# Another order of a head's steps in the attention of a chained attention and two-layer kernel

## The chip, the cores and the metric

The kernel runs on one core of a Trainium2 chip. The core has TensorE (PE; its weight loads are listed as PEld), VectorE (DVE), ScalarE (ACT), GpSimd (POOL) and SyncE (SP, whose queue issues the DMAs). Each engine works through its own list of instructions in order and waits on semaphores that the others raise. The metric is the time of one execution on the device in microseconds, as the median of several runs. Beside it there is one profiled execution with a trace of every instruction.

## The reference

The inputs are q, k, v of 4 batches, 8 heads, 576 tokens and 64 columns each, and a row s of 576 numbers for each head. All arithmetic is float32.

```
scores = q @ k^T / 8
cum    = cumsum(max(s, 0))
bias   = min(-(cum[query] - cum[key]), 0)
attn   = softmax(causal(scores + bias))
x      = attn @ v                        # heads side by side: 4 x 576 x 512
xn     = (x - mean) / sqrt(var + 1e-6) * g_ln
x1     = x + max(xn @ w_ch1, 0) @ w_ch2
u      = x1 + (mixing of the tokens with U @ V)
out    = u + max(u @ w_ch1', 0) @ w_ch2'
```

## The kernel before

The kernel has two phases. First come the 32 heads of the attention, one after another; then the two layers with their matrix products, which the change leaves alone. Between them the first input of the layers is normalised and transposed while the last heads are under way.

To keep float32 accuracy on TensorE, each operand of a product is split into a rounded part (hi) and a remainder (lo), and three or two products are added up. GpSimd splits q, k and v of each head (split_scores, split_values), ScalarE and VectorE split the probabilities.

A head has 576 queries in five tiles (0 to 4) of 128, the last of 64. The mask is causal, so tile i has only the keys up to its own end: 128, 256, 384, 512 and 576 columns. For each tile the steps are, in the order in which they depend on one another:

- scores (TensorE, L611 and L613): products of queries with rounded keys and with their remainders, and the mask. Tiles 0 to 3 use the two banks of ps_s in turn, tile 4 uses ps_acc.
- bias_and_max (VectorE, L1055): adds the cumulative sums cum_b, writes prob and the row's extreme to neg_max. The first tile of a head waits for the load of cum_b (c_loaded).
- exponential (ScalarE, L862): in place in prob.
- transpose_probs (TensorE, L622): one 128x128 transpose for each block of keys (64x64 results for tile 4), into one of three banks in turn. It waits for the exponential and for the low copy of the tile three places before, which had the same bank.
- probs_high (ScalarE, L867) and probs_low (VectorE, L1062): the rounded part and the remainder of the transposed probabilities, into pt_hi and pt_lo.

When a head has all its pt_hi and pt_lo, its product with the values follows inside the next head's steps: times_values in two parts (TensorE, L642 to L644), part 0 for the first 64 queries and part 1 for the other 512, both through one bank, ps_x. out_copy (ScalarE, L877) copies each part to ot. transpose_out (TensorE, L652) turns it back into the same ps_x. invert_sums and out_scale (VectorE, L1070, L1072, L1079) divide by the row sums and write x_head. Part 0 of the next head waits for that x_head, since it overwrites ps_x. So in the steps of one head, written as `m, p`, three heads meet: its own tiles 2 to 4, tiles 0 and 1 of the head after, and the product of the head before (`before(m, p)`, `after(m, p)`).

The order of these steps is written out by hand, in a function head_alone for each engine; nothing plans it. The heads 2 to 29 run in a loop, two in each turn; the first two and the last two stand outside it with small differences: in the last but one VectorE normalises the first input of the layers (`not more and not final`), and in the last one ScalarE and VectorE split the first weights (`final`).

GpSimd's work for a head is in a fixed order too: split_values of the head, which waits until part 1 of the head before has been multiplied (ot_done), then split_scores of the head after next, then a piece of the splitting of the layers' second weights. SyncE issues for a head, in this order, the loads of the next values (which wait for split_values), of q and k three heads on, of cum_b two heads on (which waits until the head's own biases are done), and the store of x_head:

```python
if exists(u + 1):
    load_v(u + 1)
if exists(u + 3):
    load_qk(u + 3, 1 - p)
if exists(u + 2):
    load_sums(u + 2, p)
if not first:
    store_head(*before(m, p))
```

Of the kernel before, what the change touches and what calls it, by code (L numbers as in the profile page):

```python
# [15 lines left out]
QT = -(-S // P)  # L16
# [81 lines left out]
def chain_kernel(nc, q, k, v, s, g_ln, wa1, wa2, U, V, wb1, wb2, out):  # L98
    ctx = ExitStack()
    with ctx:  # L100
# [129 lines left out]
        pt_done, pt_hi_done, pt_lo_done = sem("pt_done"), sem("pt_hi_done"), sem("pt_lo_done")  # L230
# [75 lines left out]
        def before(m, p):  # L306
            return (m, 0) if p else (m - 1, 1)

        def after(m, p):
            return (m + 1, 0) if p else (m, 1)  # L310
# [283 lines left out]
        def _(pe):  # L594
# [4 lines left out]
            def scores(m, p, i):  # L599

                u = 2 * m + p
                q2, k_hi, k_lo = qk_his[p][:, 0], qk_his[p][:, 1], k_los[p]
                if i == 0:
                    pe.wait_ge(qk_lo_done, 2 * u + 2)

                wait(pe, biased_done, QT * u + (i - 2 if i < 2 else i - 1 if i < QT - 1 else 0))
                for lo, hi, bank in score_parts(i):

                    diag = i * P < hi
                    for n, kk in enumerate((k_hi, k_lo)):  # L610
                        last = nc.tensor.matmul(bank, q2[:, i * P:(i + 1) * P], kk[:, lo:hi], start=(n == 0), stop=(n == 1 and not diag))  # L611
                    if diag:
                        last = nc.tensor.matmul(bank[:, i * P - lo:hi - lo], ident_b[:], mask_b[:, 0:hi - i * P], start=False, stop=True)  # L613
                last.then_inc(scores_done, 1)

            def transpose_probs(m, p, i):
                u = 2 * m + p

                waits_apart(pe, (exp_done, QT * u + i + 1), (pt_lo_done, QT * u + i + 1 - tiles_since(p, i)))
                r, bank = rows(i), pt_bank(p, i)  # L620
                for c in range(i + 1):
                    last = nc.tensor.transpose(bank[:, c * r:(c + 1) * r], prob_of(i)[0][0:r, c * P:(c + 1) * P], ident[0:r, 0:r])  # L622
                last.then_inc(pt_done, 1)

            def times_values(m, p, a):

                u = 2 * m + p
                if a == 0:
                    pe.wait_ge(pt_lo_done, QT * u + QT)
                    pe.wait_ge(v_split, u + 1)  # L630

                    wait(pe, x_head_done, u)
                else:

                    pe.wait_ge(ot_copied, 2 * u + 1)
                begin, end = PARTS[a:a + 2]
                tiles = -(-end // P)
                for c in range(tiles):
                    lo, hi = max(c * P, begin), end
                    bank = ps_x[0:DV, lo - begin:end - begin]  # L640
                    high, low = (pt[:, c * ROW + lo:c * ROW + hi] for pt in (pt_his[p], pt_los[p]))
                    nc.tensor.matmul(bank, v2[:, c, 0], high, start=(c == 0), stop=False)  # L642
                    nc.tensor.matmul(bank, v2[:, c, 0], low, start=False, stop=False)  # L643
                    last = nc.tensor.matmul(bank, v2[:, c, 1], high, start=False, stop=(c == tiles - 1))  # L644
                last.then_inc(ot_done, 1)
# [8 lines left out]

            def head_alone(m, p, first=False, more=True, final=False):
                scores(m, p, 2)
                if not first:
                    times_values(*before(m, p), 0)
                transpose_probs(m, p, 0)
                scores(m, p, 3)  # L660
                transpose_probs(m, p, 1)
                scores(m, p, 4)
                if not first:
                    times_values(*before(m, p), 1)
                transpose_probs(m, p, 2)
                if not final:
                    scores(*after(m, p), 0)
                transpose_probs(m, p, 3)
                if not first:
                    transpose_out(*before(m, p))  # L670
                transpose_probs(m, p, 4)
                if not final:
                    scores(*after(m, p), 1)

            def up_plain(g):

# [174 lines left out]
        def _(act):  # L851
# [6 lines left out]
            def exponential(m, p, i):  # L858
                u, w = 2 * m + p, width(i)
                at, least = prob_of(i)  # L860
                act.wait_ge(biased_done, QT * u + i + 1)
                nc.scalar.activation(at[:, 0:w], at[:, 0:w], ACT.Exp, bias=least, scale=-1.0).then_inc(exp_done, 1)  # L862

            def probs_high(m, p, i):
                act.wait_ge(pt_done, QT * (2 * m + p) + i + 1)
                r = rows(i)
                nc.scalar.activation(pt_of_queries(pt_his[p], i),  # L867
                                     pt_bank(p, i)[:, 0:(i + 1) * r].rearrange("p (c r) -> p c r", r=r), ACT.Copy)\
                    .then_inc(pt_hi_done, 1)

            def out_copy(m, p, a):
                u = 2 * m + p
                act.wait_ge(ot_done, 2 * u + a + 1)
                if a == 0:

                    wait(act, ox_done, u)
                nc.scalar.activation(ot[:, PARTS[a]:PARTS[a + 1]], ps_x[0:DV, 0:PARTS[a + 1] - PARTS[a]], ACT.Copy).then_inc(ot_copied, 1)  # L877

            def head_alone(m, p, first=False, more=True, final=False):
                probs_high(m, p, 0)  # L880
                if not first:
                    out_copy(*before(m, p), 0)
                exponential(m, p, 2)
                probs_high(m, p, 1)
                exponential(m, p, 3)
                if not first:
                    out_copy(*before(m, p), 1)
                probs_high(m, p, 2)
                if final:
                    weights_high(0)  # L890
                probs_high(m, p, 3)
                exponential(m, p, 4)
                if final:
                    for t in range(2):
                        scale_input(0, 0, t)
                if not final:
                    exponential(*after(m, p), 0)
                probs_high(m, p, 4)
                if not final:
                    exponential(*after(m, p), 1)  # L900

            def scale_input(n, half, t):
                act.wait_ge(centred_done, rows_before(n) + 2 * half + t + 1)
# [3 lines left out]
            def weights_high(g, part=0):  # L907

                a = g % 2
                if not form(g):  # L910
                    if part == 0:
                        act.wait_ge(raw_loaded[a], 16 * (g // 2 + 1))
                        wait(act, y1_done, g - 1)
                        nc.scalar.activation(w1_plain(a)[:, 0], raw[:, a], ACT.Copy).then_inc(w1_hi_a_done, 1)
                    return
                to, src, n = w1_form(a), w1_form(a, w1_f), formed(g + 1)
                if part == 0:
                    act.wait_ge(sums_a_done, n)
                    nc.scalar.activation(to[:, I6:I7 + 1, 0], src[:, I6:I7 + 1, 1], ACT.Copy)
                    nc.scalar.activation(to[:, I1, 0], raw[:, a, 0:2, 0:P], ACT.Copy).then_inc(w1_hi_a_done, 1)  # L920
                else:
                    act.wait_ge(sums_b_done, n)
                    nc.scalar.activation(to[:, I3, 0], src[:, I3, 1], ACT.Copy)
                    nc.scalar.activation(to[:, I2:I4 + 1, 0], raw[:, a, 2:4].rearrange("p c (j n) -> p j c n", j=2), ACT.Copy)\
                        .then_inc(w1_hi_b_done, 1)
# [100 lines left out]
        def _(dve):  # L1026
# [55 lines left out]
            def head_alone(m, p, first=False, more=True, final=False):  # L1082
                bias_and_max(m, p, 2)
                probs_low(m, p, 0)
                bias_and_max(m, p, 3)
                probs_low(m, p, 1)
                bias_and_max(m, p, 4)
                probs_low(m, p, 2)
                if not more and not final:
                    dve.wait_ge(gain_loaded, 16)  # L1090
                    normalise(0, 0)
                if final:
                    weights_low(0)
                if not final:
                    bias_and_max(*after(m, p), 0)
                probs_low(m, p, 3)
                if not first:
                    invert_sums(*before(m, p))
                    out_scale(*before(m, p))
                probs_low(m, p, 4)  # L1100
                if not final:
                    bias_and_max(*after(m, p), 1)

            def normalise(n, half):

# [195 lines left out]
```

## Time and profile before

| | |
|---|---|
| median of 3 runs | 1125.46 us (1124.86 to 1128.21) |
| profiled execution | 1126.14 us, of which span from first to last instruction 1124.4 us |
| mean granted clock of TensorE in the span | 0.974 |
| TensorE (PE) busy | 1056.5 us, 94% of the span |
| VectorE, ScalarE, GpSimd busy | 744.6, 493.6, 449.3 us |

In a row of the time line the first number is the start in us from the span's start, the second the duration; several alike in a row are merged (x5). What stands in brackets is the idle time of the engine before it and what the profile takes to have ended it. A wait for several semaphores is put down to the one that the profile saw last, which need not be the one that mattered.

### The profile page before, as it was taken

To read this page: it belongs to the slowest core of one execution; us is meant where nothing else is said; L and a number is where in the kernel's file an instruction comes from. 1 tells how busy PE (TensorE), PEld (TensorE's weight loads), DVE (VectorE), ACT (ScalarE), POOL (GpSimd) and SP (SyncE) were. 2 spreads that over 40 slices of the span, in tenths; PEclk is the share of its full clock that TensorE was granted. 3 is DMA by queue.
4 is the path that set the end of the run, shared out by engine and by line. 5 is a ranking of instruction groups with operands and counts; after the bars stand their busy time and mean duration, and the time that the engine had idled before them with its cause. 6 is when DMAs were issued, how large, how long until landed. Compare 5 with 4: busy or idle time off the path is not lost.

```text
span 1124.4 us, 19788 instructions
## 1 busy us (share of the span) xinstructions
PE 1056.5 (94%) x6776; PEld 918.4 (82%) x6776; DVE 744.6 (66%) x1543; ACT 493.6 (44%) x977; POOL 449.3 (40%) x473
## 2 busy tenths in 40 slices
PE   5888888888798999999999999999999999999998
PEld 4666666667587888899889888889888988988887
DVE  4666666666557867867857867885865766765533
ACT  4565656566434444434344433643423433423321
POOL 6776767667204533333323323332332323332100
PEclk9899989899799999999999999999999999999999
DMA  6654444455152222231222253342142223233131
GB/s 220 202 144 142 130 126 139 131 144 167 54 152 76 79 91 76 75 113 58 94 94 75 76 171 111 119 145 94 57 128 98 75 82 125 75 95 110 59 124 46
DMA packets 117860, 122.90 MB, mean 109 GB/s; under 512 B 44000, under 2 KB 84960, under 8 KB 117792
## 3 DMA queue, kind: packets, MB, share of 16 engines
q1 hardware_dynamic: 117792, 121.99, 34.8%
q8 instruction: 43, 0.70, 0.3%
q14 instruction: 25, 0.20, 0.1%
HBM read 103.01 MB, written 18.95 MB: 108 GB/s over the span
## 4 chain that ended last, share of the span: by engine, by line
PE 84%; DVE 7%; ACT 5%; issue 2%; DMA 1%; POOL 0%; DVEq 0%; SPq 0%; POOLq 0%; ACTq 0%
PE ps_up L706 9%; PE ps_up L708 9%; PE ps_up L707 9%; PE ps_acc L753 6%; PE ps_acc L752 6%; PE ps_acc L754 6%; PE ps_s L753 5%; PE ps_s L752 5%; PE ps_s L754 5%; DVE pt_lo L1062 3%; PE ps_x L642 3%; PE ps_up L622 3%; PE ps_s L611 2%; PE ps_x L643 2%; PE ps_x L644 2%; ACT pt_hi L867 2%
## 5 line engine op out<-in xcount | busy, mean ns | idle before, releaser
L706 PE MATMUL ps_up<-z,w 128*128 128x256 f32 x896 | 255.4, 285 | 5.0 <-DVE z L1159 3.8
L708 PE MATMUL ps_up<-z,w 128*128 128x256 f32 x896 | 254.0, 284 | 0.0
L707 PE MATMUL ps_up<-z,w 128*128 128x256 f32 x896 | 254.0, 283 | 0.0
L546 POOL TENSOR_TENSOR w_f<-raw 128x256 f32<-128x256 f32 x64 | 66.2, 1034 | 408.9 <-DMA raw<-in_moe_w_ch 402.1
L706 PEld LDWEIGHTS ps_up<-z,w 128*128 128x128 f32 x896 | 171.7, 192 | 11.6 <-DVE z L1159 4.3
L707 PEld LDWEIGHTS ps_up<-z,w 128*128 128x128 f32 x896 | 171.9, 192 | 5.0
L708 PEld LDWEIGHTS ps_up<-z,w 128*128 128x128 f32 x896 | 172.3, 192 | 0.0
L752 PE MATMUL ps_acc<-w_hi,h 128*128 128x512 f32 x320 | 126.9, 397 | 2.1 <-DVE x_res L1185 2.1
L753 PE MATMUL ps_acc<-w_lo,h 128*128 128x512 f32 x320 | 126.8, 396 | 0.0
L754 PE MATMUL ps_acc<-w_hi,h 128*128 128x512 f32 x320 | 126.1, 394 | 0.0
L862 ACT ACTIVATE prob<-prob,neg_max 128x128 f32<-128x128 f32 (+4 forms) x160 | 92.9, 600 | 45.4 <-DVE neg_max L1055 44.2
L1018 ACT ACTIVATE h<-cs 128x768 fp32r<-128x768 f32 x64 | 54.1, 846 | 130.0 <-DVE cs L1265 130.0
L1267 DVE SCALAR_TENSOR_TENSOR h<-cs,h 128x768 fp32r<-128x768 f32 x64 | 67.7, 1058 | 58.3 <-ACT h L1018 58.3
L753 PE MATMUL ps_s<-w_lo,h 128*128 128x512 f32 x256 | 101.4, 396 | 0.0
L752 PE MATMUL ps_s<-w_hi,h 128*128 128x512 f32 x256 | 101.3, 396 | 0.0
L754 PE MATMUL ps_s<-w_hi,h 128*128 128x512 f32 x256 | 101.0, 394 | 0.0
L1016 ACT ACTIVATE h<-ps_up 128x256 fp32r<-128x256 f32 x64 | 24.5, 383 | 167.8 <-PE ps_up L708 167.7
L622 PE MATMUL ps_up<-ident_f,prob 128*128 128x128 f32 (+1 forms) x352 | 56.4, 272 | 37.3 <-DVE pt_lo L1062 34.2
L1062 DVE TENSOR_TENSOR pt_lo<-ps_up,pt_hi 128x256 fp32r<-128x256 f32 (+4 forms) x112 | 53.9, 481 | 44.9 <-ACT pt_hi L867 44.2
L1006 ACT ACTIVATE sp<-ps_up 128x256 f32<-128x256 f32 x64 | 24.4, 382 | 113.3 <-PE ps_up L708 113.1
L1055 DVE CUSTOM_DVE_ANT_0 prob<-ps_s,cum_b 128x128 f32<-128x128 f32 (+3 forms) x128 | 60.9, 486 | 17.9 <-PE ps_s L613 14.8
L754 PEld LDWEIGHTS ps_acc<-w_hi,h 128*128 128x128 f32 x320 | 60.0, 187 | 14.5
(161 smaller groups left out, 2549.0 us busy)
## 6 DMA issues: line engine op xcount, KB each, us to landing
raw<-in_moe_w_ch SPq DMA_DIRECT2D x80, 512.0 KB, 3.6
qk_raw<-in_q SPq DMA_DIRECT2D x32, 288.0 KB, 2.8
qk_raw<-in_k SPq DMA_DIRECT2D x32, 288.0 KB, 3.2
cum_b<-cum_dram SPq DMA_DIRECT2D x32, 288.0 KB, 4.1
x_in<-x_dram SPq DMA_DIRECT2D x18, 512.0 KB, 4.5
u_dram<-x_in SPq DMA_DIRECT2D x9, 512.0 KB, 2.8
v_raw<-in_v SPq DMA_DIRECT2D x32, 128.0 KB, 2.2
w_f<-in_moe_w_ch SPq DMA_DIRECT2D x4, 1024.0 KB, 8.4
```

The lines of the kernel that those rows point to most:

```text
L546: pool.tensor_tensor(to[:, I5, 1], a21, a22, ALU.add).then_inc(s1_done, 1)
L622: last = nc.tensor.transpose(bank[:, c * r:(c + 1) * r], prob_of(i)[0][0:r, c * P:(c + 1) * P], ident[0:r, 0:r])
L706: nc.tensor.matmul(bank, w_hi, z_hi, start=(start and c == 0), stop=False, skip_group_check=True)
L707: nc.tensor.matmul(bank, w_hi, z_lo, start=False, stop=False, skip_group_check=True)
L708: last = nc.tensor.matmul(bank, w_lo, z_hi, start=False, stop=(stop and c == 1), skip_group_check=True)
L752: nc.tensor.matmul(acc[t], h_hi, w2_hi[:, j], start=(j == 0), stop=False)
L753: nc.tensor.matmul(acc[t], h_hi, w2_lo[:, j], start=False, stop=False)
L754: last = nc.tensor.matmul(acc[t], h_lo, w2_hi[:, j], start=False, stop=(j == JC - 1))
L862: nc.scalar.activation(at[:, 0:w], at[:, 0:w], ACT.Exp, bias=least, scale=-1.0).then_inc(exp_done, 1)
L1055: nc.vector.tensor_tensor_reduce(out=like(to[:, 0:w]), in0=scored, in1=like(cum_b[p][:, 0:w]), scale=-SCALE, scalar=3.0e38, op0=ALU.add, o ...
L1062: nc.vector.tensor_tensor(pt_of_queries(pt_los[p], i), pt_bank(p, i)[:, 0:(i + 1) * r].rearrange("p (c r) -> p c r", r=r), pt_of_queries(p ...
L1267: nc.vector.scalar_tensor_tensor(out=h_lo[:, HT:4 * HT], in0=cs[:], scalar=0.0, in1=h_hi[:, HT:4 * HT].bitcast(F32), op0=ALU.max, op1=ALU. ...
```

## The change

Only the order within head_alone changes, for TensorE, ScalarE and VectorE, and the wait of times_values.

- TensorE: score tile 3 comes ahead of transposes 0, score tile 4 ahead of transposes 1, score tile 1 of the next head right behind its score tile 0 and ahead of transposes 3. Part 0 of the product comes behind transposes 0.
- times_values: part 0 waits for one low copy of its head (`QT * u + 1`), as it reads only tile 0; the wait for all five stands now ahead of part 1.
- ScalarE: the copy of the product's part 0 comes first; exponential 3 ahead of high copy 1, exponential 4 ahead of the copy of part 1; the next head's exponentials 0 and 1 ahead of high copy 3.
- VectorE: bias 4 ahead of low copy 1; the next head's biases 0 and 1 ahead of low copy 2; the inversion and out_scale ahead of low copy 3. In the last but one head the normalising comes ahead of low copy 2, in the last head the split of the weights stays behind it.

```diff
@@ TensorE, times_values
                 if a == 0:
-                    pe.wait_ge(pt_lo_done, QT * u + QT)
+                    pe.wait_ge(pt_lo_done, QT * u + 1)
                     pe.wait_ge(v_split, u + 1)
                     wait(pe, x_head_done, u)
                 else:
+                    pe.wait_ge(pt_lo_done, QT * u + QT)
                     pe.wait_ge(ot_copied, 2 * u + 1)
@@ TensorE, head_alone
                 scores(m, p, 2)
+                scores(m, p, 3)
+                transpose_probs(m, p, 0)
                 if not first:
                     times_values(*before(m, p), 0)
-                transpose_probs(m, p, 0)
-                scores(m, p, 3)
+                scores(m, p, 4)
                 transpose_probs(m, p, 1)
-                scores(m, p, 4)
                 if not first:
                     times_values(*before(m, p), 1)
                 transpose_probs(m, p, 2)
                 if not final:
                     scores(*after(m, p), 0)
+                    scores(*after(m, p), 1)
                 transpose_probs(m, p, 3)
                 if not first:
                     transpose_out(*before(m, p))
                 transpose_probs(m, p, 4)
-                if not final:
-                    scores(*after(m, p), 1)
@@ ScalarE, head_alone
-                probs_high(m, p, 0)
                 if not first:
                     out_copy(*before(m, p), 0)
+                probs_high(m, p, 0)
                 exponential(m, p, 2)
+                exponential(m, p, 3)
                 probs_high(m, p, 1)
-                exponential(m, p, 3)
+                exponential(m, p, 4)
                 if not first:
                     out_copy(*before(m, p), 1)
                 probs_high(m, p, 2)
                 if final:
                     weights_high(0)
+                if not final:
+                    exponential(*after(m, p), 0)
+                    exponential(*after(m, p), 1)
                 probs_high(m, p, 3)
-                exponential(m, p, 4)
                 if final:
                     for t in range(2):
                         scale_input(0, 0, t)
-                if not final:
-                    exponential(*after(m, p), 0)
                 probs_high(m, p, 4)
-                if not final:
-                    exponential(*after(m, p), 1)
@@ VectorE, head_alone
                 bias_and_max(m, p, 2)
                 probs_low(m, p, 0)
                 bias_and_max(m, p, 3)
+                bias_and_max(m, p, 4)
                 probs_low(m, p, 1)
-                bias_and_max(m, p, 4)
-                probs_low(m, p, 2)
                 if not more and not final:
                     dve.wait_ge(gain_loaded, 16)
                     normalise(0, 0)
+                if not final:
+                    bias_and_max(*after(m, p), 0)
+                    bias_and_max(*after(m, p), 1)
+                probs_low(m, p, 2)
                 if final:
                     weights_low(0)
-                if not final:
-                    bias_and_max(*after(m, p), 0)
-                probs_low(m, p, 3)
                 if not first:
                     invert_sums(*before(m, p))
                     out_scale(*before(m, p))
+                probs_low(m, p, 3)
                 probs_low(m, p, 4)
-                if not final:
-                    bias_and_max(*after(m, p), 1)
```

## Rows read from the trace of the kernel before

**Rows 1.** The page: busy time of PE; granted clock in 40 slices.

```profile
PE 1056.5 (94%) x6776; PEld 918.4 (82%) x6776; DVE 744.6 (66%) x1543; ACT 493.6 (44%) x977; POOL 449.3 (40%) x473
...
PEclk9899989899799999999999999999999999999999
```

**Rows 2.** Windows: stretch, length, busy time of each engine, clock, DMA share, GB/s.

```profile
26.96:272.60 245.64, 209.30 (x1541) 166.95 (x1541) 155.39 (x505) 148.56 (x337) 174.17 (x170) 0.93 0.52 147
229.97:238.14 8.17, 6.97 (x56) 5.61 (x56) 5.44 (x18) 5.23 (x13) 5.86 (x7) 1.00 0.54 144
238.14:247.97 9.83, 8.44 (x56) 6.62 (x56) 5.67 (x18) 5.46 (x13) 6.50 (x7) 0.83 0.44 120
272.60:297.29 24.69, 18.79 (x114) 14.30 (x115) 15.73 (x42) 12.99 (x28) 9.80 (x11) 0.79 0.23 60
297.29:1124.40 827.11, 813.93 (x5039) 725.75 (x5037) 560.88 (x953) 320.10 (x590) 248.74 (x270) 0.99 0.30 96
```

**Rows 3.** Waits from 9 to 308 us: total, times, longest.

```profile
PEld ps_up L622 <- issue: 41.0, 32, 2.1
```

**Rows 4.** Time line of a short head, 230 to 241 us: PE.

```profile
231.49 0.25 PE L642 MATMUL ps_x<-pt_hi,v 128*66 128x64 f32 x1
...
231.69 0.33 PE L622 MATMUL ps_pt<-ident_f,prob 128*128 128x128 f32 x1
...
232.47 0.40 PE L622 MATMUL ps_up<-ident_f,prob 128*128 128x128 f32 x2
...
233.29 0.42 PE L642 MATMUL ps_x<-pt_hi,v 128*66 128x512 f32 x1
...
235.45 0.55 PE L622 MATMUL ps_up<-ident_f,prob 128*128 128x128 f32 x3
...
236.52 0.47 PE L652 MATMUL ps_x<-ident_f,ot 66*128 66x66 f32 x5
...
238.12 0.50 PE L622 MATMUL ps_up<-ident_f,prob 64*128 64x64 f32 x5 [1.13 <-DVE pt_lo L1062]
```

**Rows 5.** The same time line: DVE and ACT.

```profile
230.94 0.49 DVE L1062 TENSOR_TENSOR pt_lo<-ps_up,pt_hi 128x320 fp32r<-128x320 f32 x1 [0.16 <-ACT pt_hi L867]
231.35 0.41 DVE L1055 CUSTOM_DVE_ANT_0 prob<-ps_s,cum_b 128x256 f32<-128x256 f32 x1
...
231.69 0.55 DVE L1055 CUSTOM_DVE_ANT_0 prob<-ps_s,cum_b 128x384 f32<-128x384 f32 x1
...
235.65 0.59 ACT L877 ACTIVATE ot<-ps_x 66x512 f32<-66x512 f32 x1 [1.38 <-PE ps_x L644]
...
236.65 0.56 DVE L1062 TENSOR_TENSOR pt_lo<-ps_up,pt_hi 128x384 fp32r<-128x384 f32 x1 [2.13 <-ACT pt_hi L867]
...
237.13 0.28 DVE L1055 CUSTOM_DVE_ANT_0 prob<-ps_s,cum_b 128x128 f32<-128x128 f32 x1
...
237.21 1.05 ACT L862 ACTIVATE prob<-prob,neg_max 128x576 f32<-128x576 f32 x2
...
237.34 0.69 DVE L1062 TENSOR_TENSOR pt_lo<-ps_pt,pt_hi 128x512 fp32r<-128x512 f32 x1
...
237.95 0.15 DVE L1070 TENSOR_SCALAR inv_sum<-ps_x 128x5 f32<-128x5 f32 x1
...
238.46 0.49 DVE L1079 TENSOR_TENSOR x_head<-ps_x,inv_sum 128x320 f32<-128x320 f32 x1
```

**Rows 6.** The same time line: POOL's split of the values, SP's issues.

```profile
235.76 0.46 POOL L519 TENSOR_SCALAR v<-v_raw 128x320 fp32r<-128x320 f32 x1 [2.06 <-issue]
...
236.30 0.87 POOL L521 TENSOR_TENSOR v<-v_raw,v 128x320 fp32r<-128x320 f32 x1
...
237.43 0.40 SPq L349 DMA_DIRECT2D v_raw<-in_v  x1
...
240.12 0.33 SPq L355 DMA_DIRECT2D cum_b<-cum_dram  x1
```

**Rows 7.** The tile cum_b: its 32 loads, from issue to landing.

```profile
DMA to landing us min/median/max: 3.7/4.1/5.2
```

## The prediction

> **What bounds the kernel now.** I read the page first. It gives TensorE (PE) 94% of the span, and PE's granted clock shows where that is not so: the level of 2.4 GHz holds (a 9 is 90% or more) once the first 11 of the 40 slices are over, and wavers before [rows 1]. Those first slices are the attention, the only part the diff touches. Next I cut the span into stretches [rows 2]. The layers after the attention last 827.11 us, with PE busy for 813.93: the change leaves them as they are. The 28 heads between the inversion (L1072) at 26.96 us and the one at 272.60 take 245.64 us, 8.77 each. Two kinds of head make up that mean: 8.17 us at clock 1.00, and 9.83 us at 0.83, which says that part of that head ran at the lower level, 1.2 GHz. With 8.2 and 9.8 the mean asks for about ten long heads. Even in a short head PE is busy for 6.97 us of 8.17. So a head is no stream of PE work but a ring of waits, and the third view, the waits, names its gap: 41.0 us in 32 times, 1.28 each, ahead of transposes (L622) [rows 3].
>
> The time line of one short head shows which [rows 4]. The product's second part (times_values part 1) runs from 233.29 to 235.45. Transposes of tile 2, score tile 0 of the next head, transposes of tile 3 and the transpose of the output follow without a gap, the last from 236.52. Then the five 64x64 transposes of tile 4 wait until 238.12. The view puts this down to DVE's pt_lo. But by the code that wait asks only for tile 1's remainder, done long before, and for exponential 4. On ScalarE (ACT) that exponential stands behind the output copy (235.65), and behind the high copies of tiles 2 and 3; the row at 237.21 is the exponential with the next head's first [rows 5]. So the ring is: product's second part, output copy, two high copies, exponential 4, transposes 4, their high and low copies, product's first part, scores 3 and 4, product's second part: 8.17 us.
>
> **The change part by part.** Nothing is added or removed in work: every matmul, exponential and copy stays, at the durations shown. No DMA moves in its queue.
>
> Exponential 4 goes ahead of the output copy: the 1.28 us gap has its cause removed, since score tile 4 and its bias and maximum lie before the product's second part. Score tile 1 moves from behind transposes 4 to behind score tile 0, and fills the place. The first part's finer wait takes it off the last low copy, which had run 230.94 to 231.43 just before it at 231.49 [rows 4, 5]; that copy is now asked for by the second part, with the first part (231.49 to 231.69, 0.20 us), score tile 4 and transposes 1 (232.47 to 233.29, 0.82 us, the two in turned order) before it.
>
> If nothing else were late, PE would set the head: 6.97 us busy in the short head, and a little less where the drain of a matmul overlaps the next one. I take 6.7 to 6.95 as that floor.
>
> Something else is late: the cumulative sums cum_b, which bias_and_max of the next head's tile 0 needs. SyncE (SP) issues them behind the values and behind q and k, and the load of the values waits for GpSimd's (POOL's) split, which itself starts only after the product's second part. I count from X, the end of that part's issue (235.45). The split starts at 235.76 and ends at 237.17; SP issues the values at 237.43 and cum_b at 240.12, which is X + 4.67 [rows 6]. It lands 4.1 us later in the median [rows 7], at X + 8.77; with about 0.2 us to start a waiting operation, that bias can start at X + 8.95 at the earliest, where X belongs to the head before. Now it starts at 237.13 [rows 5], 1.68 after its own head's X, or X + 9.85: the 0.9 us of slack hide the load today. When heads get shorter, that cover is gone.
>
> Why a late bias hurts more in the new order: VectorE (DVE) now has the next head's biases 0 and 1 ahead of low copies 2, 3 and 4 and ahead of the inversion and out_scale, and all of them are queued behind one wait. ACT has the next head's exponentials 0 and 1 ahead of the high copies 3 and 4 in the same way. So I walk DVE from that bias to the end of low copy 4, by starts of successive operations [rows 5]: bias 0 0.21 (237.13 to 237.34), bias 1 0.34 (231.35 to 231.69), low 2 0.48 (236.65 to 237.13), the two inversions 0.51 (237.95 to 238.46), out_scale 0.42 (0.49 long, overlapped by 0.07 as its neighbours are), low 3 0.61 (237.34 to 237.95), low 4 0.49 to its end: 3.06 us. A wait of 0.15 (0.06 in the row above, 0.4 as an upper bound) leads to the product's second part, and that takes 2.16 (233.29 to 235.45): 5.37 us from the bias to the next X.
>
> PE's own way agrees: the first part also waits until x_head of the head before has been scaled out of ps_x, 2.03 us after the bias; 0.15 for the wait, 0.20 for the first part and 0.82 for score 4 and transposes 1 make 3.20. ACT about keeps up: between the bias and low copy 4 it has two exponentials (1.05 us for the longer pair at 237.21) and high copies 3 and 4 (at most 0.59 each, like the output copy of as many columns) [rows 5], which with 0.36 for the bias itself end 2.6 us after its start at the latest, and low copy 4 starts at 2.57.
>
> So one load spans two heads: X to the bias 8.95, the bias to the X after next 5.37, together 14.32, which gives 7.16, say 7.2 us a head. This is above PE's floor, so about 0.5 us of PE idle is left in each head, and I place it before the product's first part, with x_head as releaser.
>
> POOL was idle for 2.06 us ahead of the split in this head [rows 6], and busy for 5.86 or 6.50 us in a head [rows 2], so 7.2 still covers it, and the scores of the head after next have their rounded q and k in time.
>
> The clock: in the long head of rows 2 it falls after the stretch of transposes with the 1.28 us gap and the shorter wait at the first part. The new order has score tiles 0, 1, 2 and 3 in that stretch and one gap of 0.5. I expect falls to become rare, but no row shows that order; bounds: none, or ten as now at 1.6 us each.
>
> Two stretches are left. The last two heads take 24.69 us [rows 2], some 8 more than two short ones: DVE also normalises the first input there and ACT splits the first weights. Normalising moves ahead to a place where DVE waits anyway, and the last head's exponential 4 (0.7 us) leaves the end of its chain. An estimate of 3.5 us gained, 0 to 6. The first two heads: 0.5, 0 to 1.
>
> Sum: 28 x (8.77 - 7.2) = 44.0, plus 3.5, plus 0.5: 48 us off the profiled execution's 1126.14 (span 1124.4, 1.7 outside it), so 1078. The median of the runs shown, 1125.46, is 0.7 lower, less than I can resolve.
>
> **The rivals.** First, the clock keeps falling as often: ten heads at 1.6 us give back 16 us, 1094. For it: all of today's falls come in heads whose PE is busy 86% of the time (8.44 us of 9.83), so idling alone isn't extreme. Against: the gap that stands in that stretch shrinks by more than half.
>
> Second, the load lands later, as heads follow faster and the DMA share grows from 0.54 [rows 2]. Its longest landing now is 5.2 us [rows 7]: half of the extra 1.1 goes into each head, 7.75 us, which is 1094. The Trainium skill (DMA: Bandwidth & Descriptors, Latency and other measured facts) says that an access to HBM takes 0.2 us on average and 2 us under high load. By that figure, as an estimate, the landing would grow by up to 1.8 us, a head to 8.1, and the time to 1103. The trace agrees only in part: 5.2 us is its longest.
>
> Third, the load is not what decides (it lands after 3.7 us, the shortest now, or SP issues sooner): then PE's floor does, at 6.7 to 6.95 us a head, which is 1064 to 1071. Against it: the split, the five issues and the landing follow one another by waits and by queue order, which the diff leaves alone.
>
> Fourth, slower than before. The place is bias 0 of the next head, with all of DVE's and half of ACT's queue behind it. A head is (landing + 4.85 + 5.37) / 2, so it costs more than 8.77 from a landing of 7.3 us on; at 8 us a head would take 9.1, and the time would be 1136. For it: what is behind the wait is more than before. Against it: no landing of the 32 is above 5.2, and the longer the head, the fewer bytes a microsecond.
>
> That the change does nothing (another ring of 8.7 us that I missed) is the last: 1123 to 1129.
>
> **How the numbers follow.** The forecast has 60%, with 1070 to 1086 as its own range (landing 3.9 to 4.4 us, the end's bounds, one or two falls). The clock has 15%, the late landing 11% (4 of them past 1100), PE's floor 6%, slower 5%, nothing 3%. The range of 1064 to 1100 takes in the clock's case, landings to 5.2 us and the floor, and leaves out 12%; a tenth of the forecast may still miss on a size. About 0.3%, 3.4 us, is what a measurement can tell from no change: faster 0.92, same 0.03, slower 0.05.
>
> **What would show it.** Right: the gap ahead of L622 gone; heads of 7.1 to 7.4 us at clock 1.00; DVE idle before bias 0 (L1055 of 128x128) with the load of cum_b landing just before it; PE idle before L642 with x_head or pt_lo as releaser; the stretch after the attention still 827 us. Wrong: bias 0 starting without a wait for cum_b (floor), heads under clock 0.9 as often as now (clock), landings above 5 us (load), or ps_x's own chain of copy, transpose and scaling longer than the 5.4 us I gave the bias.

## The result, and the profile after

The changed kernel takes 1119.74 us in the median of 12 runs (1117.30 to 1122.87), the kernel before 1125.42 in 12 runs beside it. The ratio is 0.9941, 95% interval 0.9925 to 0.9956: faster by 0.6%, where the forecast said 1078 us, faster by 4%, and its range ended at 1100. The sign was right, and the gain was about an eighth of the 48 us forecast.

The page of the changed kernel, busy time of PE and the granted clock in 40 slices, beside [rows 1]:

```profile
PE 1063.3 (95%) x6776; PEld 923.8 (82%) x6776; DVE 738.1 (66%) x1543; ACT 491.4 (44%) x977; POOL 449.2 (40%) x473
...
PEclk9888888989899999999999999999999999999999
```

The slices of the attention hold 8 in place of 9: the clock got worse. The windows of the changed kernel, cut at the same instructions as [rows 2] (stretch, length, busy time of PE, PEld, DVE, ACT and POOL, clock, DMA share, GB/s):

```profile
25.43:273.25 247.82, 219.85 (x1543) 173.98 (x1542) 152.45 (x504) 146.68 (x337) 174.84 (x170) 0.88 0.51 147
...
168.24:177.68 9.44, 7.72 (x52) 6.01 (x51) 5.52 (x18) 5.24 (x13) 5.13 (x6) 0.82 0.37 112
177.68:185.65 7.97, 7.75 (x61) 6.12 (x60) 5.34 (x19) 5.25 (x13) 7.08 (x8) 1.00 0.60 162
...
273.25:292.97 19.72, 15.06 (x106) 11.67 (x106) 15.26 (x41) 12.57 (x27) 9.95 (x11) 0.91 0.34 91
292.97:1120.10 827.13, 813.45 (x5039) 725.86 (x5037) 558.30 (x954) 320.62 (x590) 248.14 (x270) 0.99 0.30 96
```

The 28 heads, which were to lose 44 us, gained 2.2 (247.82 against 245.64). All that the change gained came from the ends: 5.0 us in the last two heads (19.72 against 24.69), 1.5 in the first (25.43 against 26.96). The layers are as before (827.13 against 827.11), and the span of the profiled execution is 1120.1 us against 1124.4. A head is 8.85 us in the mean, and now heads alternate: the pair above has 9.44 us at clock 0.82 and 7.97 at 1.00, and from the third head on the long ones take 9.3 to 10.7 us, the short ones mostly 7.7 to 8.4.

The waits of the changed kernel in those heads (total, times, longest) name two:

```profile
PEld ps_up L622 <- issue: 22.3, 14, 1.7
...
DVE prob L1054 <- PE ps_up L622: 19.8, 9, 2.5
DVE prob L1054 <- DMA cum_b<-cum_dram: 9.6, 4, 3.3
```

The wait ahead of transposes, which was to vanish, is there in 14 heads, every other one, at 1.6 us. And DVE waits for cum_b ahead of the next head's bias 0, as forecast. The nine that are put down to PE are such waits too: by the code bias 0 waits only for the load, for score tile 0 and for transposes 0 of the head before, and in the one shown below (166.88) the last two were over. The time line of the changed kernel through such a pair:

```profile
166.29 0.52 PE L622 MATMUL ps_up<-ident_f,prob 64*128 64x64 f32 x5
...
166.88 0.29 DVE L1054 CUSTOM_DVE_ANT_0 prob<-ps_s,cum_b 128x128 f32<-128x128 f32 x1 [2.23 <-PE ps_up L622]
...
167.22 0.99 ACT L862 ACTIVATE prob<-prob,neg_max 128x128 f32<-128x128 f32 x2 [1.50 <-DVE neg_max L1054]
...
167.24 0.44 PE L611 MATMUL ps_s<-qk_hi 128*128 128x384 f32 x1 [0.43 <-DVE neg_max L1054]
...
167.58 0.55 DVE L1061 TENSOR_TENSOR pt_lo<-ps_up,pt_hi 128x384 fp32r<-128x384 f32 x1
...
168.29 0.23 PE L613 MATMUL ps_s<-mask_b,ident_b 128*128 128x128 bf16 x1
...
169.56 0.48 DVE L1061 TENSOR_TENSOR pt_lo<-ps_up,pt_hi 128x320 fp32r<-128x320 f32 x1
...
170.15 0.30 PE L622 MATMUL ps_up<-ident_f,prob 128*128 128x128 f32 x1 [1.62 <-issue]
170.54 0.22 PE L643 MATMUL ps_x<-pt_hi,v 128*66 128x64 f32 x1
...
171.55 0.78 PE L643 MATMUL ps_x<-pt_hi,v 128*66 128x512 f32 x1
...
175.35 0.55 PE L622 MATMUL ps_pt<-ident_f,prob 128*128 128x128 f32 x3
175.67 0.46 POOL L519 TENSOR_SCALAR v<-v_raw 128x320 fp32r<-128x320 f32 x1 [4.14 <-issue]
...
177.31 0.40 SPq L349 DMA_DIRECT2D v_raw<-in_v  x1
...
179.95 0.33 SPq L355 DMA_DIRECT2D cum_b<-cum_dram  x1
...
184.29 0.29 DVE L1054 CUSTOM_DVE_ANT_0 prob<-ps_s,cum_b 128x128 f32<-128x128 f32 x1 [2.01 <-DMA cum_b<-cum_dram]
```

Score tile 3 ends at 168.52 (168.29 + 0.23), and transposes 0 stand still until 170.15. They wait for exponential 0 and for a low copy. Exponentials 0 and 1 (167.22) were over at 168.21, low copy 2 (167.58) at 168.13. What is over just before 170.15 is low copy 4 (169.56 + 0.48 = 170.04). So transposes 0 of this head wait for tile 4 of the head before.

The code says why. Ten tiles of two heads go round three banks (`pt_bank`: `(QT * p + i) % 3`), and ten isn't a multiple of three: tile 4 of the odd head (number 9) and tile 0 of the next even head (number 0) both get bank 0, one right after the other. `tiles_since`, the function that says how many tiles back the same bank was used, gives 1 for it, not 3. The description ahead of the prediction, "the tile three places before", holds for seven of the ten tiles; tiles 1 and 2 of the even head have the tile four places before, which is over sooner, and its tile 0 has the one just before. In the order before, the seam cost nothing: transposes 0 stood behind the product's first part, which had waited for the same low copy.

### The profile page after: what moved, and what is told of

It reads as the page before. It is cut to its first block, busy times and chain, and to the rows that moved or that the text cites. A ratio compares the mean times of both kernels' runs of the same rounds, so it can differ in the third digit from the quotient of the medians.

```text
span 1120.1 us, 19806 instructions
## 1 busy us (share of the span) xinstructions
PE 1063.3 (95%) x6776; PEld 923.8 (82%) x6776; DVE 738.1 (66%) x1543; ACT 491.4 (44%) x977; POOL 449.2 (40%) x473
## 4 chain that ended last, share of the span: by engine, by line
PE 85%; DVE 4%; DMA 4%; issue 3%; SPq 1%; ACT 1%; POOL 1%; DVEq 0%; POOLq 0%; ACTq 0%
PE ps_up L706 9%; PE ps_up L708 9%; PE ps_up L707 9%; PE ps_acc L753 6%; PE ps_acc L752 6%; PE ps_acc L754 6%; PE ps_s L753 5%; PE ps_s L752 5%; PE ps_s L754 5%; PE ps_s L611 3%; DMA cum_b<-cum_dram 3%; PE ps_up L622 3%; PE ps_x L643 2%; PE ps_x L644 2%; PE ps_x L645 2%
## 5 line engine op out<-in xcount | busy, mean ns | idle before, releaser
L546 POOL TENSOR_TENSOR w_f<-raw 128x256 f32<-128x256 f32 x64 | 68.7, 1073 | 410.1 <-DMA raw<-in_moe_w_ch 403.1
L862 ACT ACTIVATE prob<-prob,neg_max 128x128 f32<-128x128 f32 (+4 forms) x160 | 96.3, 603 | 56.3 <-DVE neg_max L1054 52.4
L622 PE MATMUL ps_up<-ident_f,prob 128*128 128x128 f32 (+1 forms) x352 | 57.6, 276 | 21.7 <-issue 21.7
L754 PEld LDWEIGHTS ps_acc<-w_hi,h 128*128 128x128 f32 x320 | 60.0, 187 | 14.5
L752 PEld LDWEIGHTS ps_acc<-w_hi,h 128*128 128x128 f32 x320 | 60.5, 189 | 13.6 <-DVE x_res L1183 2.3
```

The costliest lines, as they stand in the source:

```text
L546: pool.tensor_tensor(to[:, I5, 1], a21, a22, ALU.add).then_inc(s1_done, 1)
L752: nc.tensor.matmul(acc[t], h_hi, w2_hi[:, j], start=(j == 0), stop=False)
L754: last = nc.tensor.matmul(acc[t], h_lo, w2_hi[:, j], start=False, stop=(j == JC - 1))
```

## The experiments

Four theories to begin with. **A**: two things in one ring, the load of cum_b and the shared bank. **B**: the load alone. **C**: the bank alone. **D**: the finer wait carries the gain. Each kernel ran beside the kernel before, whose median was 1125.4 to 1129.0 us from set to set, so that the ratios compare better than the times. The last two columns are the length of the 28 heads in us, cut as in [rows 2], and their mean granted clock.

```
kernel                          median us  ratio to before (95%)    28 heads, clock
before                          1125.42                             245.64  0.93
after                           1119.74    0.9941 (0.9925-0.9956)   247.82  0.88
e1  other banks                 1080.05    0.9585 (0.9563-0.9607)   209.50  0.99
e2  cum_b first                 1080.41    0.9594 (0.9573-0.9616)   208.67  0.99
e3  both                        1066.74    0.9457 (0.9429-0.9484)   193.63  0.99
e4  before, cum_b first         1126.16    0.9993 (0.9979-1.0007)   245.95  0.93
e5  e3, finer wait undone       1092.39    0.9699 (0.9665-0.9732)   216.63  0.98
e6  transposes 0 later          1088.67    0.9656 (0.9634-0.9678)   218.80  0.97
e7  after, finer wait undone    1114.98    0.9904 (0.9882-0.9927)   235.40  0.95
e8  before, other banks         1131.39    1.0042 (1.0021-1.0063)   249.78  0.92
e10 after, more matmuls         1099.18    0.9763 (0.9725-0.9801)   225.60  0.99
e9  e3, spread weight loads     1060.88    0.9406 (0.9376-0.9436)   189.03  1.00
```

**e1: the seam taken out.** Another round of the same three banks, in which no tile has the bank of the tile just before it:

```diff
+BANKS = (0, 1, 0, 2, 1, 0, 2, 0, 1, 2)
-            return (up[0], up[1], ps_pt[:])[(QT * p + i) % 3]
+            return (up[0], up[1], ps_pt[:])[BANKS[QT * p + i]]
-            return 3 if n >= 3 else n + 2 * QT - next(x for x in range(2 * QT - 1, -1, -1) if x % 3 == n % 3)
+            return next(d for d in range(1, 2 * QT) if BANKS[(n - d) % (2 * QT)] == BANKS[n])
```

> The changed kernel with another assignment of the three transpose banks, so that transposes 0 of an even head no longer take the bank of tile 4 of the head before. Theory A (two things in one ring: the load of cum_b, and transposes 0 of an even head waiting for low copy 4 of the head before): the 1.62 us idle ahead of transposes 0 goes, the ring of two heads shrinks from 17.5 to 14.4 to 15 us, 28 heads give 35 to 45 us, 1075 to 1088. Theory B (the load alone sets the pace): the idle time moves to the next wait, less than 8 us gained, 1112 or more. Theory C (the bank alone): the same as A, but with no wait for cum_b left, 1062 to 1070.

Measured 1080.05 us, as theory A has it, and 2 us from the forecast for the whole change. Two heads of e1 by windows, and then its time line:

```profile
138.21:152.81 14.60, 13.71 (x112) 10.95 (x110) 10.66 (x37) 10.48 (x25) 12.34 (x12) 1.00 0.60 162
```

```profile
144.47 0.29 DVE L1055 CUSTOM_DVE_ANT_0 prob<-ps_s,cum_b 128x128 f32<-128x128 f32 x1 [1.68 <-DMA cum_b<-cum_dram]
...
146.79 0.22 PE L644 MATMUL ps_x<-pt_hi,v 128*66 128x64 f32 x1 [0.57 <-DVE x_head L1079]
```

Here stands what the prediction described: 7.3 us a head, bias 0 waiting for the load, and half a microsecond of PE idle ahead of the product's first part, released by x_head. Theory B is out: the load was left as it was, and 40 us went.

**e2: the load taken out.** Only SP's order changes:

```diff
                 u = 2 * m + p
+                if exists(u + 2):
+                    load_sums(u + 2, p)
                 if exists(u + 1):
                     load_v(u + 1)
                 if exists(u + 3):
                     load_qk(u + 3, 1 - p)
-                if exists(u + 2):
-                    load_sums(u + 2, p)
```

> The changed kernel with SyncE issuing cum_b ahead of the values, q and k. Theory A: the wait ahead of bias 0 goes, but transposes 0 of an even head still wait for low copy 4: an even head of about 7.8 us, an odd one of 6.8, mean 7.3, 1072 to 1088. Theory B (the load alone): all heads at PE's floor, 1062 to 1070. Theory C (the bank alone): no change from the changed kernel, 1115 to 1122.

Measured 1080.41: A again, with heads of 7.82 and 6.79 us in turn. C, the bank alone, is out too, since only the load was moved. Either edit breaks the ring, and each alone gives nearly the same.

**e3: both.**

> Both edits, other banks and cum_b ahead. Theory A: neither wait is left, PE's floor of 6.7 to 6.95 us a head, 1060 to 1070. Theory B: as with cum_b ahead alone. Theory C: as with the banks alone.

Measured 1066.74, as A has it. Two heads of e3 by windows:

```profile
103.87:110.66 6.79, 6.79 (x57) 5.61 (x57) 5.33 (x18) 5.24 (x13) 6.04 (x7) 1.00 0.66 172
110.66:117.30 6.64, 6.64 (x56) 5.45 (x56) 5.33 (x19) 5.20 (x13) 6.39 (x7) 1.00 0.61 181
```

PE is busy for all of 6.79 and 6.64 us: this is the floor that the prediction put at 6.7 to 6.95.

**e4 and e8: the same two edits in the kernel before.**

> The kernel before with cum_b issued ahead of the values, q and k. Theory A: no change within 0.3%, since the load was hidden there with 0.9 us of slack, 1122 to 1129. Theory B, that the load also paced the kernel before: 1090 to 1110.

> The kernel before with the other banks. Theory A: no change, since transposes 0 stood there behind the product's first part, which had waited for low copy 4 already: 1122 to 1129. Theory F, that the shared bank cost the kernel before as well: 1100 to 1115.

The load ahead: 1126.16, no change, so it was hidden there. The banks: 1131.39, 0.4% slower, where no change was expected. Its 28 heads are 4.1 us longer at a slightly lower clock: twelve of them are long ones of 9.7 us or more, where the kernel before has ten, and such a head is some 1.6 us longer than the others. So the seam cost nothing in the old order; why the other banks brought two more long heads is open.

**e6: the order alone.** The seam stays, but transposes 0, which wait at it, come after the product's first part and score tile 4:

```diff
-                transpose_probs(m, p, 0)
                 if not first:
                     times_values(*before(m, p), 0)
                 scores(m, p, 4)
+                transpose_probs(m, p, 0)
                 transpose_probs(m, p, 1)
```

> The changed kernel with old banks and old queue, but transposes 0 behind the product's first part and score tile 4, just ahead of transposes 1. Theory A (what costs is that transposes 0 hold up the first part and score tile 4 while they wait for the bank): those two now run during the wait, the ring of two heads shrinks to some 14.8 us, 1080 to 1090. Theory E (the wait for low copy 4 itself costs, wherever it stands): less than 10 us gained, 1110 or more.

Measured 1088.67, as A has it. Most of the cost is not the wait for low copy 4 itself but what stands behind the waiting transposes in PE's order: the first part and score tile 4 (170.54 to 171.55 above). Not all of the gain is that, since the clock came back too (0.97 against 0.88), and the 28 heads are still 9.3 us longer than in e1.

**e5 and e7: the finer wait undone**, in e3 and in the changed kernel:

```diff
-                    pe.wait_ge(pt_lo_done, QT * u + 1)
+                    pe.wait_ge(pt_lo_done, QT * u + QT)
```

> The kernel with other banks and cum_b ahead, but the product's first part waits for all five low copies again. Theory A: with both other waits gone this one decides: low copy 4 ends some 0.6 us after the first part's place, so 0.5 us more a head than the 6.7 there, 28 heads 15 us, 1078 to 1086. Theory D (the finer wait is worth nothing, as the second part needs that low copy anyway): 1063 to 1070.

> The changed kernel with the finer wait undone: the product's first part waits for all five low copies. Theory A: no change from the changed kernel within 0.3%, since in even heads transposes 0 ahead of it wait for the same low copy, and odd heads have slack, 1116 to 1124. Theory D, the finer wait carries the gain: back at 1125 or above.

In e3 it costs 26 us, 0.8 us a head where 0.5 was expected, and 1092.39 lies above the range given. So the finer wait is worth much once the other two waits are gone. The time line of e5 shows the wait itself:

```profile
152.53 0.22 PE L644 MATMUL ps_x<-pt_hi,v 128*66 128x64 f32 x1 [0.78 <-DVE pt_lo L1062]
```

In the changed kernel the finer wait is worth nothing, so D is out, and without it the time is 4.8 us less, where no change was expected (the two intervals just touch). The 28 heads have clock 0.95 there instead of 0.88, which led to the next run.

**e10: the clock by itself.** By its two levels a mean of 0.88 says that PE ran at 1.2 GHz for 24% of 247.82 us, 59 us; before it was 14% of 245.64, 34 us [rows 2]. In e1 it is 0.99. If the gap ahead of transposes 0 brings the falls, work put into it must make the kernel faster (lines joined and cut at "..."):

```diff
-                    for n, kk in enumerate((k_hi, k_lo)):
-                        last = nc.tensor.matmul(..., start=(n == 0), stop=(n == 1 and not diag))
+                    again = 2 if p == 0 and i == 3 else 0
+                    for a in range(again + 1):
+                        for n, kk in enumerate((k_hi, k_lo)):
+                            last = nc.tensor.matmul(..., start=(n == 0), stop=(n == 1 and (a < again or not diag)))
```

> The changed kernel with work added: in even heads the two products of score tile 3 are done three times over (each time anew into the same bank, so the result is the same), which puts about 1.1 us of matmuls into the 1.62 us in which TensorE waits ahead of transposes 0. Theory G (a good half of what is missing is the clock, which falls because of that gap): the falls go or become few, a pair of heads needs about 16 us instead of 17.5, 1092 to 1105, faster for more work. Theory H (the falls have nothing to do with the gap): no change or slower by up to 15 us, 1118 to 1135.

Measured 1099.18: 64 more matmuls, 20 us less. The 28 heads of e10 by windows, and low copy 4 with transposes 0 of an even head in its time line:

```profile
25.09:250.69 225.60, 209.41 (x1602) 168.42 (x1602) 151.90 (x504) 146.06 (x337) 176.09 (x171) 0.99 0.57 162
```

```profile
156.59 0.48 DVE L1064 TENSOR_TENSOR pt_lo<-ps_up,pt_hi 128x320 fp32r<-128x320 f32 x1
...
157.18 0.30 PE L625 MATMUL ps_up<-ident_f,prob 128*128 128x128 f32 x1 [0.70 <-issue]
```

The gap shrank to 0.70 us and the clock came back. The wait for the bank stayed: low copy 4 ends at 157.07, transposes 0 start at 157.18. H, that the falls have nothing to do with the gap, is out.

**e9: a version that beats both.** e3 still had 8.5 to 8.7 us in each of its first three heads. There the four loads of second weights stood behind the first two heads; e9 spreads them over SP's loop:

```diff
             load_second(0)
-            load_second(KC)
             head_alone(0, 1)
-            load_second(2 * KC)
-            load_second(3 * KC)
-            with sp.Fori(1, LAST_M - 1) as m:
-                head_alone(m, 0)
-                head_alone(m, 1)
+            for c, (begin, end) in enumerate(((1, 3), (3, 6), (6, 9), (9, LAST_M - 1))):
+                if c:
+                    load_second(c * KC)
+                with sp.Fori(begin, end) as m:
+                    head_alone(m, 0)
+                    head_alone(m, 1)
```

> The kernel with other banks and cum_b ahead, and the four loads of the second weights, 1 MB each, spread over the heads instead of all four behind the first two heads. Theory A: the first three heads there need 8.5 us instead of 6.7 because their small loads queue behind those 4 MB, so 3 to 6 us are gained, 1061 to 1065. If these heads are slow for another reason: 1066 to 1070.

Measured 1060.88, at the low end of what A has. The loads of cum_b (from issue to landing, min, median, max), first in e3, then in e9:

```profile
DMA to landing us min/median/max: 3.1/3.4/9.8
```

```profile
DMA to landing us min/median/max: 3.2/3.6/6.3
```

```profile
24.36:213.39 189.03, 188.50 (x1542) 154.90 (x1542) 149.32 (x504) 146.12 (x337) 174.59 (x170) 1.00 0.71 196
```

The last is e9's 28 heads by windows: PE is busy for 188.50 of 189.03 us, at full clock.

## Why the prediction was wrong

**Right: what bound the kernel before.** Exponential 4 behind the output copy made the gap, and moving it up took that gap away: in the changed kernel transposes 4 (166.29 above) start without a wait, and the waits ahead of L622 are those of transposes 0.

**Right: the load of cum_b.** X + 8.95 for the next bias but one: in the changed kernel from X at 175.35 to the bias at 184.29, 8.94 us. The load landed as forecast, 4.1 us after its issue in the median, so the late landing of the second rival did not come:

```profile
DMA to landing us min/median/max: 3.5/4.1/5.9
```

The 0.2 us that the sum gives to the start of a waiting operation has no row behind it. The load issued at 179.95 landed 4.0 us later, and the bias started 0.34 us after that; the smaller issue and landing made up for it. That the load was hidden before fits with e4, where going first changed nothing.

**The step that failed: "PE's own way agrees", 3.20 us from the bias to the product's second part.** It put the first part's wait down to x_head and counted score 4 and transposes 1 behind it, but passed over transposes 0, which the new order puts ahead of the first part. Their wait for the low copy of the tile that had the same bank has no term in the sum, as if that tile always lay three back. At the seam it lies one back, and then the first part, score 4 and transposes 1 come after low copy 4 and not beside it. Measured: bias to transposes 0 3.27 us (166.88 to 170.15), transposes 0 to the second part 1.40 (to 171.55), 4.67 in place of 3.2.

**The second step that failed: the clock.** "I expect falls to become rare" rested on the gap's being gone. It came back at the seam, 1.62 us in the row at 170.15 against 1.13 at 238.12 before [rows 4], and the time at the lower level rose from 34 to 59 us. The second part, for the most part at 1.2 GHz, took 3.80 us (171.55 to 175.35) in place of 2.16. The bias to the next X is then 8.47 us and not 5.37: 1.46 by the bank, 1.64 by the clock. The rival with the clock had ten falls as before at worst; that they could cost more than before was left out.

**Where 46 us went.** 28 heads were to take 28 x 7.2 = 201.6 us and took 247.8. With the clock kept up (e10) they take 225.6: 22 us are the clock's. With the bank changed (e1), 209.5: another 16 are the wait for the bank. Some 4 of the 8 left lie in e1's first two heads, where loads of weights stand in the queue (18.7 us from 23.82 to 42.55, against 14.4); cum_b lands after 6.5 us there and after 4.1 in the other heads. The two causes are not independent, since the wait makes the gap; the shares are those of this path.

**The load's place in the ring** made it worse than one wait: an even head's late X delays the issue of cum_b for the next even head, so that even heads alone form a ring of 17.4 us (bias 166.88 to bias 184.29), while the odd ones run along. This is why either edit sufficed to free some 40 us.

**The rivals.** None of the five gave this cause. In size the last was nearest, another ring of about 8.7 us that was missed: the 28 heads went at 8.85, and the time lies below its 1123 because the ends gained 6.5 us where 4 were forecast (the first heads 1.5, above their bound of 1). In kind it was the sentence under "wrong", that ps_x's chain might be longer than the 5.4 us given to the bias: PE's way was longer, but by a bank, not by ps_x. The 1136 of the fourth rival leaves out the 4 us that the sum gives to the ends; with them it is 1132.

Two things are open: why e7 has fewer falls than the changed kernel though its gap at the seam is nearly as long (its odd heads have a gap too, at the first part), and why two more heads are long in e8.

## What to carry to other kernels

When an instruction is moved up on an in-order engine, its own waits go along, and everything behind it inherits them: for each moved step write down which wait it has at every turn of the loop, buffers that go round included, at the seam where the round doesn't come out even. Where a load is hidden by slack, work out the slack at the period you hope for; here the load that stood last could simply go first (e2). And a gap on TensorE can cost more than its length, by the clock: here 1.62 us of gap came with 1.64 us more in the product's second part.

## What the runs showed of the hardware

With the same matmuls, the granted clock went with the gap. With a gap of 1.13 us ahead of transposes 4 in every head the 28 heads had 0.93 (before); with 1.62 in every other head, and a shorter one of 0.43 ahead of score tile 3 (167.24), 0.88 (after); with gaps of 0.6 to 0.8 us it was 0.98 to 0.99 (e1, e5, e10). Adding some 0.9 us of matmuls to each even head (the gap went from 1.62 to 0.70) made the 28 heads 22 us faster in sum. The Trainium skill (TensorE: Matmul & The Clock Gate, Part 1) has it that the lower level is the default and that activity releases it; e10 agrees, with 0.99 against 0.88. What made a head with a gap fall or not fall, no run here told apart.

In e3 the loads of cum_b, 288 KB each, landed 3.4 us after their issue in the median, but one in the first heads, issued right behind two loads of 1 MB in the same queue, after 9.8. With those spread out (e9) the longest was 6.3.
